# First expert's w1 loaded in two halves, its later weights behind the first two tiles of x, and the first turn of x ahead of the last row product

## The diff under test

The load of the star's w1 becomes two loads of 1 MB, by columns 0 to 511 and 512 to 1023, with a semaphore each (`w1_first`, `w1_loaded`). SyncE issues the second half once the first tile of x has landed, and w2 once the second tile has landed; before, w1 was issued whole and w2 waited for the scatters of the third batch element. Each up product on TensorE waits for its own half, and ScalarE, which splits w1 later, waits for both. In TensorE's order the turn of the first tile of x stands ahead of the last `to_row`, and not behind it.

```diff
-        w1_loaded, w2_loaded = sem("w1_loaded"), sem("w2_loaded")
+        w1_loaded, w2_loaded, w1_first = sem("w1_loaded"), sem("w2_loaded"), sem("w1_first")
...
             sp.wait_ge(star_ready, 1)
             e_0 = sp.value_load(star_i[0:1, 0:1], min_val=0, max_val=E - 1)
-            for dst, src, loaded in ((w1_sb, w1, w1_loaded), (w2_sb, w2, w2_loaded)):
-                if loaded is w2_loaded:
-                    sp.wait_ge(x_scattered, 16 * QT * (B - 1))
-                sp.dma_start(dst[:, :, :], src[bass.ds(e_0, 1), :, :].rearrange("a (c p) f -> p (a c) f", p=P)
+            for cols, loaded in ((slice(0, 512), w1_first), (slice(512, F), w1_loaded)):
+                sp.dma_start(w1_sb[:, :, cols], w1[bass.ds(e_0, 1), :, cols].rearrange("a (c p) f -> p (a c) f", p=P)
                              ).then_inc(loaded, 16)
+                sp.wait_ge(x_loaded[0] if loaded is w1_first else x_loaded[1], 16)
+            sp.dma_start(w2_sb[:, :, :], w2[bass.ds(e_0, 1), :, :].rearrange("a (c p) f -> p (a c) f", p=P)
+                         ).then_inc(w2_loaded, 16)
...
-            def tail():
+            def tail(last_row=None):
...
                 def up_first(par, n):
 
                     pe.wait_ge(xT_hi_made, par + 1)
-                    pe.wait_ge(w1_loaded, 16)
+                    pe.wait_ge((w1_first, w1_loaded)[n], 16)
...
                 turn_x(0, 0)
+                if last_row is not None:
+                    to_row(last_row)
                 turn_x(0, 1)
                 up_first(0, 0)
...
                     values(k)
-                to_row(NB - 1)
-                tail()
+                tail(NB - 1)
...
                 act.sem_inc(w1_hi_made, 8)
+                act.wait_ge(w1_first, 16)
                 act.wait_ge(w1_loaded, 16)
```

## What the kernel has to compute

```python
# attention: q, k, v are 4 x 8 x 768 x 64
keep = (pos_k < n_sink) | ((rel >= 0) & (rel < window))      # n_sink 4, window 128
a = softmax(where(keep, q @ k.T / sqrt(64), -1e9))
x = (a @ v).transpose(0, 2, 1, 3).reshape(3072, 512)
# experts: w_gate 512 x 8, w1 8 x 512 x 1024, w2 8 x 1024 x 512
logits = x @ w_gate + modality_bias[modality_id]
e_idx, gate_w = argmax(logits), softmax(logits)[e_idx]
for e in range(8):
    h = maximum(x[e_idx == e] @ w1[e], 0)
    out[e_idx == e] = gate_w * (h @ w2[e])
# maxout: m1, m2, m3 512 x 768, w_out 768 x 512
y = maximum(maximum(out @ m1, out @ m2), out @ m3) @ w_out
```

## Where the time went without the edit

| | |
|---|---|
| median of 3 runs | 951.82 us (950.67 to 952.88) |
| profiled execution: its own time, its span | 952.68 us, 951.1 us |
| TensorE busy (matmuls) | 918.1 us, 97% of the span |
| mean granted TensorE clock | 0.993 |
| share of the chain that ended last: PE, DMA, DVE | 91%, 4%, 2% |
| idle of TensorE at L641 before the first tile of x | 6.32 us, ended by the load of xr |
| weight loads of the experts | 6 issues of 2048 KB, median 11.2 us to landing |
| stores of y (128 tokens, 256 KB as a tile of x) | median 2.4 us to landing |
| HBM read, written | 52.77 MB, 21.52 MB |

### Profiler output for the unedited kernel

The page is one execution under the profiler, slowest core; times in us unless marked ns, Lnnn a source line. Parts: engine busy times, 40 slices in busy tenths (PEclk is TensorE's granted clock), DMA queues, the critical chain, the costliest instruction groups (busy, mean ns, idle before and its releaser), DMA issues.

```text
span 951.1 us, 15323 instructions
## 1 busy us (share of the span) xinstructions
PE 918.1 (97%) x5140; PEld 748.1 (79%) x5140; DVE 383.8 (40%) x1176; ACT 309.8 (33%) x759; POOL 136.8 (14%) x228
## 2 busy tenths in 40 slices
PE   5999999969999999999999899999999999999996
PEld 3787878744788888888888788888888888888885
DVE  6778787847532224422225752123022122121220
ACT  5777777733311113311113631112112112112111
POOL 3112322223032222220001000100100100001001
PEclk9999999979999999999999999999999999999999
DMA  4455644364611113611111210201101000000001
GB/s 143 153 189 186 234 130 152 102 238 177 222 45 44 45 44 89 220 45 44 44 44 46 71 44 0 89 1 45 44 0 55 33 0 22 23 1 34 12 1 47
DMA packets 30702, 75.06 MB, mean 79 GB/s; under 512 B 4864, under 2 KB 6960, under 8 KB 30640
## 3 DMA queue, kind: packets, MB, share of 16 engines
q1 hardware_dynamic: 20096, 46.41, 14.9%
q0 software_dynamic: 8992, 26.80, 8.0%
q10 hardware_dynamic: 1552, 1.10, 0.4%
HBM read 52.77 MB, written 21.52 MB: 78 GB/s over the span
## 4 chain that ended last, share of the span: by engine, by line
PE 91%; DMA 4%; DVE 2%; issue 1%; POOL 1%; ACT 0%; POOLq 0%; DVEq 0%
PE bank L646 23%; PE bank L648 23%; PE bank L647 23%; PE bank L568 5%; PE bank L615 4%; PE bank L582 4%; PE bank L590 2%; PE bank L675 2%; PE bank L703 2%; DMA xr<-x_sorted 2%; PE bank L641 1%; PE bank L603 1%; PE bank L712 1%; PE bank L769 1%; DMA x_sorted<-x_rows,pos 1%
## 5 line engine op out<-in xcount | busy, mean ns | idle before, releaser
L648 PE MATMUL bank<-yT_hi,m_lo 128*128 128x512 f32 x432 | 168.2, 389 | 0.0
L647 PE MATMUL bank<-yT_lo,m_hi_b 128*128 128x512 f32 x288 | 112.1, 389 | 0.0
L646 PE MATMUL bank<-yT_hi,m_hi_b 128*128 128x512 f32 x288 | 112.1, 389 | 0.0
L1588 DVE TENSOR_TENSOR b_sb<-bank,a_sb 128x512 f32<-128x512 f32 x36 | 24.9, 691 | 192.5 <-PE bank L648 192.5
L648 PEld LDWEIGHTS bank<-yT_hi,m_lo 128*128 128x128 f32 x432 | 81.1, 188 | 16.9
L1076 ACT ACTIVATE gT_hi<-g_sb 128x512 fp32r<-128x512 f32 x36 | 22.8, 632 | 198.2 <-DVE g_sb L1591 198.2
L550 POOL DMA_INDIRECT out<-o_sb,marks_by_row x24 | 23.3, 972 | 382.8 <-ACT o_sb L1091 328.0
L646 PE MATMUL bank<-w_hi,xT_hi 128*128 128x512 f32 x192 | 76.3, 397 | 0.0
L646 PE MATMUL bank<-w_hi,hT_hi 128*128 128x512 f32 x192 | 76.0, 396 | 0.0
L648 PE MATMUL bank<-w_hi,xT_lo 128*128 128x512 f32 x192 | 75.0, 391 | 0.0
L648 PE MATMUL bank<-w_hi,hT_lo 128*128 128x512 f32 x192 | 74.9, 390 | 0.0
(11 more groups left out here) (227 smaller groups left out, 1571.4 us busy)
## 6 DMA issues: line engine op xcount, KB each, us to landing
w_sb<-in_moe_w SPq DMA_DIRECT2D x6, 2048.0 KB, 11.2
xr<-x_sorted POOLq DMA_DIRECT2D x28, 256.0 KB
y_dense<-y POOLq DMA_DIRECT2D x26, 256.0 KB, 2.4
kT<-in_k_t SPq DMA_DIRECT2D x16, 400.0 KB, 7.0
qT<-in_q_t SPq DMA_DIRECT2D x16, 384.0 KB, 5.7
v_in<-in_v_p SPq DMA_DIRECT2D x16, 384.0 KB, 3.0
yr<-y_dense SPq DMA_DIRECT2D x6, 1024.0 KB, 5.6
m_sb<-in_moe_w SPq DMA_DIRECT2D x6, 768.0 KB
```

Source lines behind the costliest of these rows:

```text
L646: pe.matmul(psum, a_hi, b_hi, start=first, stop=False)
L647: pe.matmul(psum, a_hi, b_lo, start=False, stop=False)
L648: return pe.matmul(psum, a_lo, b_hi, start=False, stop=last)
L1588: dve.tensor_tensor(b_sb[:, f % 2, :], bank[b0 + 1][:, :], a_sb[:, f % 2, :], ALU.max).then_inc(b_kept, 1)
```

## On the chip

Faster: a run takes 0.52% less time than it did.

| | before | after |
|---|---|---|
| median | 952.13 us (5 runs, 950.67 to 952.88) | 946.87 us (5 runs, 946.36 to 949.56) |
| ratio, 95% interval | | 0.9948 (0.9931 to 0.9964) |
| span of the profiled execution | 951.1 us | 944.7 us |
| TensorE busy (matmuls) in it | 918.1 us | 916.1 us |
| mean granted clock in it | 0.993 | 0.996 |

The kernel became faster by 5.3 us, where 8.7 were forecast. The direction was right; the time, 946.87 us, lies above the range of 941.2 to 946.5.

A forecast was written before the change was run, and what follows sets the result against it. TensorE was taken to bound the whole kernel except at the attention-expert seam, where it waits for x. A 9.0 us shift kept to the end, less 0.3 for a late half of w1, gave 943.1 us, range 941.2 to 946.5.

The forecast's parts named there:

- the seam is bound by DMA traffic and not by work: Between attention and experts TensorE stands still from 201.71 to 208.03 us; traffic sharing the DMA engines makes x late.
- the clock fell because TensorE stood idle: After the pause at the attention-expert seam the clock is 0.51, costing 1.1 + 2.1 us in transposes and first up product.
- the bound of 9.5: At the attention-expert seam, idle time 6.3 and clock 1.1 + 2.1: at most 9.5 us can be had.
- twice their due: Eight transposes after the wait for x take 2.21 us at the low clock, about twice what they should.
- the row product slips by 0.4 us: Last row product, now behind the first turn of x, slips 0.4 us; routing ends at 206.7 instead of 206.3.
- x landing at about 201 us: Scatters end near 197.5, then x loads alone in near 2.4 us, landing just as TensorE comes free.
- the way to lose: x still lands near 208, held up by the scatters; routing starts 7 us late; 953.5 us; slower given 0.03.
- The 217.5 us given there: In the losing case, with x near 208, the time at which the second half of w1 lands.
- the forecast's own 4.7 to 7.4 us: Second half of w1, issued at about 201, is there near 206, or near 208 if w2 shares with it.
- the shift should be kept to the end: All work after the first seam hangs on TensorE or the ranks, so 9.0 us, less 0.3, stays gained.

## Afterwards

### Why the kernel gained 5.3 us, and why the prediction of 8.7 was wrong

**The cause of the gain.** Before, TensorE waited 6.3 us for the first tiles of x, whose load took 7.14 us beside 2 MB of w2, and worked at half clock afterwards. With w2 behind the landing of x, the load takes about 3 us. That one wait, changed alone, gives 946.91 us against 951.75: in the medians as much as the whole change, within their scatter. A tile of x, from its issue to its landing, takes 2.96 us alone, 4.3 beside 1 MB and 7.1 beside 2 MB, in each case with the large load issued by another engine; the traces agree in kind with the Trainium skill, "DMA: Bandwidth & Descriptors", section "Queues, rings and completion order", by which each DMA engine takes turns between the queues that it has work for. The halves of w1 gain about 1.7 us more (945.24 against 946.91, with the row product kept first), and the reorder gives 1.0 to 1.6 us of it back (946.26 and 946.87 against 945.24).

The traces split the gain at this seam without the scatter of the runs. From the start of the last row product but one, which lies before any difference in TensorE's work, to the start of the 24 up products behind the ranks:

| | us |
|---|---|
| before | 18.23 |
| w2 behind x alone | 12.63 |
| that, and w1 in halves | 9.83 |
| that, and x turned first: after (two profiles) | 10.90, 10.77 |
| w1 in halves, the first behind the scatters, row product first (two profiles) | 9.23, 9.24 |
| the same with x turned first | 10.01 |
| w1 whole behind the scatters, w2 behind x, row product first | 12.95 |

So the wait of w2 gives 5.6 us, the halves 2.8, and the reorder takes 1.1 back: 7.3 us in all. (The rest of the 7.49 us is attention, which ran 0.16 us earlier in the profile of after.)

**What was right.** That the seam is bound by DMA traffic and not by work; that the clock fell because TensorE stood idle: with transposes in the wait it stayed at 1.00 and the first up product took 3.44 us instead of 5.54. No kernel gained more than 7.9 us (943.95 against 951.86), which leaves the bound of 9.5 standing. The eight transposes at the low clock were put at twice their due; at full clock they take 1.27 us, so 2.21 is 1.7 times that. The second half of w1 and w2 came in time: TensorE never waited for them. The shift was kept through the experts, 7.49 us at the first seam and 8.05 at the next.

**The first step that failed: "the row product slips by 0.4 us".** It slipped by 1.6, from 200.95 to 202.57 us. The forecast had x landing at about 201 us. It landed at 202.03, since the scatters ended at 198.17 and not at 197.5, and the load took 3.11 us and not 2.4. With the row product behind x in TensorE's order, that delay passes on to the routing: it ended at 207.9 us instead of the forecast 206.7, and the work after the ranks started at 208.87 instead of 207.4. That is 1.5 us of the miss at this seam: 1.1 from the order, since with the row product first again the seam was 1.07 us shorter, and 0.4 from the late x itself. With x earlier still, x first cost 0.5 to 0.8 us in the profiles and 1.6 in the medians (946.29 against 944.72). I had seen that this order could hurt, and named it as the way to lose, but priced it only for an x that comes at 208. With the reorder alone, the loads as before, x did come at 208 and the time was 953.1 us, near the 953.5 named there; but that profile has no loss at this seam, so its 1.4 us over before stay unexplained. (The 217.5 us given there for the second half of w1 doesn't follow from the forecast's own 4.7 to 7.4 us for it: issued at 208, that is 212.7 to 215.4.)

**The second step that failed: "the shift should be kept to the end".** At the seam from the experts to the maxout groups TensorE pauses twice, 3.6 us together, in either kernel. In the profile of after, the clock fell behind them (0.86 and 0.72 in two windows of 4 us; the dip) and 1.65 us were lost; in that of before it hadn't. This is chance in each execution: one and the same kernel, profiled twice, started the maxout groups at 532.99 and 533.05 us and then took 1.5 us more with the dip; the spans are 941.6 and 943.2. (The Trainium skill, "TensorE: Matmul & The Clock Gate", Part 1, calls the number of matmuls at the low clock run-variable at the start of a kernel; the two profiles show the like in the middle of one.) How frequent it is can be told only roughly, from mean clocks. Where the clock stayed at 1.00 at the first seam, profiles with the dip have a mean of 0.996 or 0.997 and profiles without it 0.998 or 0.999. Of 16 runs of the kernel after, with or without the first half of w1 held back to the end of the scatters, one has 0.998; of 17 runs of the same two kernels with the row product put first again, ten. For the kernel before it stays open: its profile without the dip has 0.993, its 60 runs have 0.991 to 0.995, and the 25 of them at 0.993 took 1.3 us longer on average than the 31 at 0.994 or 0.995, which is nearly the price of a dip. So what the dip adds to the miss is shown for the two profiles, 1.65 us, and not for the medians. Why the order of two instructions at 202 us should change what the clock does at 533 stays open too; that the dip hangs on when the pause falls is refuted by the two profiles at 532.99 and 533.05.

**The rest.** The two profiled spans differ by 6.4 us and the medians by 5.3. Over all timed runs the mean span is about 950.4 us before and 945.4 after: the profiled execution of before was 0.7 us longer than usual and that of after 0.7 shorter. The single runs scatter by 1 to 2 us to each side, which is more than the effects of some parts; what scatters is not shown, beyond the dip. So of the 3.4 us between the forecast gain and the measured one, 1.5 are traced to the first seam; up to 1.65 lie at the second, and the rest stays open.

### What to carry to other kernels

A small load that everything waits for should have the DMA engines to itself: hold back the large loads that aren't needed yet until it has landed, by a wait on its own semaphore, and split the one that is needed next. Before an instruction that waits for such a load is moved ahead of one that doesn't, ask what the second one feeds: an engine in program order passes the delay on, and here the reorder cost 0.8 to 1.1 us at the seam (1.0 to 1.6 in the medians) of a gain of 6 to 7. The fastest kernel measured has the row product first, the first half of w1 behind the scatters, the second behind the first tile of x and w2 behind the second: 943.95 and 944.72 us, 0.8% under before.

### What the hardware did that I had not expected

- The same program, in two executions that stood 0.06 us apart at that point, met a TensorE clock of 1.00 in one and of about 0.8 in the next two windows of 4 us in the other, after nearly the same pauses of about 1.4 and 2.2 us. It cost 1.5 us.
- With w2 behind x alone, a pause of 2.0 us, behind one of 0.6 and the row product, was followed by a clock of 0.60 over the next 4 us; with w1 whole behind the scatters, pauses of 1.7 and 0.7 us went with one of 0.63 from 204 to 208 us. A single pause of 1.9 us in after left it at 1.00.
- The last scatter took 7.9 us beside 2 MB of w1, 6.1 beside 1 MB and at most 3.3 with no load of weights beside it; the load of a tile of x behind it 7.1, 4.3 and 3.0 us.
- Transposes added to keep TensorE busy didn't bring their gain. In three of the four programs with added transposes the first turn of y fell into two pieces, with 0.78, 1.05 and 1.49 us between them, where it was in one piece in the profile of the fourth and in those of all kernels without added transposes. The profile calls this idle time "issue"; its cause is not shown.
